# Attention into two feed-forward layers: the weighted sums of a unit's last two groups done together

**Profiler page.** The page is one execution under the profiler, slowest core; times in us unless marked ns, Lnnn a source line. Parts: engine busy times, 40 slices in busy tenths (PEclk is TensorE's granted clock), DMA queues, the critical chain, the costliest instruction groups (busy, mean ns, idle before and its releaser), DMA issues.

```text
span 1178.8 us, 24895 instructions
## 1 busy us (share of the span) xinstructions
PE 1105.8 (94%) x7703; PEld 873.2 (74%) x7703; DVE 924.5 (78%) x3453; ACT 739.0 (63%) x1817; POOL 603.5 (51%) x704
## 2 busy tenths in 40 slices
PE   5567899999999999999999999999999999999997
PEld 2344777777688778768877876888977788888886
DVE  6999999999999888999988899993168655536341
ACT  5667886787678567767856876873453444535331
POOL 5798887766766665776666567662000111111211
PEclk9877999999999999999999999999999999999999
DMA  7302011200002110000211000000071365326301
GB/s 244 88 9 64 8 26 26 51 25 7 7 16 54 26 45 16 7 8 16 62 24 40 16 7 7 23 9 1 18 286 32 135 230 193 135 84 229 138 29 42
DMA packets 84009, 73.06 MB, mean 62 GB/s; under 512 B 60518, under 2 KB 64614, under 8 KB 83888
## 3 DMA queue, kind: packets, MB, share of 16 engines
q1 hardware_dynamic: 77712, 56.11, 15.3%
q0 software_dynamic: 3520, 10.75, 2.7%
q10 hardware_dynamic: 2656, 4.74, 1.1%
HBM read 62.14 MB, written 10.22 MB: 61 GB/s over the span
## 4 chain that ended last, share of the span: by engine, by line
PE 81%; DVE 9%; issue 4%; ACT 3%; SPq 1%; DMA 0%; POOL 0%; ACTq 0%; DVEq 0%; POOLq 0%
PE mlp L713 21%; PE mlp L704 17%; PE pv_ps L681 6%; PE sc L652 6%; PE tp L661 4%; PE tp L849 4%; DVE top L1221 3%; PE tp L850 3%; PE tp L853 3%; PE sc L822 3%; PE sc L831 3%; PE sc L823 3%; DVE larger_of L1230 3%; PE prep_ps L625 2%; PE mlp L806 2%
## 5 line engine op out<-in xcount | busy, mean ns | idle before, releaser
L538 POOL TENSOR_TENSOR probs<-scores,probs 128x576 f32<-128x576 f32 x144 | 204.0, 1416 | 205.7 <-ACT probs L959 205.6
L713 PE MATMUL mlp<-g,wout 128*128 128x320 f32 (+1 forms) x1024 | 275.7, 412 | 0.0
L1221 DVE MAX8 top<-larger_of 128x8 f32<-128x288 f32 x576 | 247.0, 449 | 4.5 <-ACT negmax L966 2.0
L713 PEld LDWEIGHTS mlp<-g,wout 128*128 128x128 f32 x1024 | 185.8, 190 | 61.6 <-issue 19.5
L1230 DVE MATCH_REPLACE8 larger_of<-top,larger_of 128x288 f32<-128x288 f32 x432 | 189.2, 443 | 0.0
L704 PE MATMUL mlp<-x_h,win_h 128*128 128x256 f32 (+1 forms) x512 | 165.0, 322 | 12.0 <-ACT mlp L1032 10.1
L704 PE MATMUL mlp<-x_h,win_l 128*128 128x256 f32 (+1 forms) x512 | 152.6, 298 | 0.0
L704 PE MATMUL mlp<-x_l,win_h 128*128 128x256 f32 (+1 forms) x512 | 152.4, 298 | 0.0
L952 ACT COPY scores<-sc 128x288 f32<-128x288 f32 x288 | 102.9, 403 | 55.3 <-PE sc L652 47.6
L1221 DVE MAX8 top<-smaller_of 128x8 f32<-128x288 f32 x288 | 131.7, 457 | 0.0
L982 ACT COPY probs_t<-tp 128x640 f32<-128x640 f32 x144 | 98.8, 686 | 48.2 <-PE tp L662 46.7
(11 more groups left out here) (226 smaller groups left out, 2135.0 us busy)
## 6 DMA issues: line engine op xcount, KB each, us to landing
w_exp<-in_moe_w SPq DMA_DIRECT2D x16, 2048.0 KB, 13.2
raw_q<-in_q SPq DMA_DIRECT2D x64, 64.0 KB, 2.1
raw_k<-in_k SPq DMA_DIRECT2D x32, 128.0 KB, 2.3
vals<-in_v SPq DMA_DIRECT2D x32, 128.0 KB, 2.4
g<-in_moe_w_in SPq DMA_DIRECT2D x8, 512.0 KB, 5.0
wout<-in_moe_w_out SPq DMA_DIRECT2D x1, 4096.0 KB, 17.1
x_rows<-g ACTq DMA_DIRECT2D x12, 256.0 KB, 2.0
x_rows<-g ACTq DMA_DIRECT2D x8, 192.0 KB, 2.1
```

The costliest lines, as they stand in the source:

```text
L538: pool.tensor_tensor(pr, scores[:, T % NSC, :], pr, ALU.subtract).then_inc(mask_done, 1)
L713: mm = pe.matmul(mlp_ps[bank_][:, 0:NB[blk]], wout[:, c, i * P:(i + 1) * P], g[:, c * NB[blk]:(c + 1) * NB[blk]], start=(c == 0), stop=(c ...
L1221: ins = dve.max(ranks(T, half, 8 * r, 8 * r + 8), folds(T, half))
```

**Starting point.**

| | us |
|---|---|
| time, median of 3 runs | 1180.93 (1180.82 to 1182.47) |
| the profiled execution's own time | 1180.56 |
| its span in the profile | 1178.8 |
| TensorE (PE) busy | 1105.8 (94%) |
| VectorE (DVE) busy | 924.5 (78%) |
| ScalarE (ACT) busy | 739.0 (63%) |
| GpSimd (POOL) busy | 603.5 (51%) |
| weighted sums (L681), PE | 103.6 in 1600 matmuls |
| chain of work that ended last, PE's share | 81% |
| the same chain, DVE's and ACT's share | 9% and 3% |

**Reference program.**

```python
# attention: 4 batches, 8 heads, 576 tokens, head size 64
scores = scale * np.matmul(q, k.transpose(0, 1, 3, 2))
kth = np.partition(scores, -32, axis=-1)[..., -32:-31]
scores = np.where(scores >= kth, scores, -1000000000.0)
attn = softmax(scores)                       # over the keys
x = np.matmul(attn, v)                       # to 2304 rows of 512
# dense layer, 512 -> 2048 -> 512
h = x @ w_in
x = np.where(h > 0, h, np.exp(np.minimum(h, 0)) - 1) @ w_out
# eight experts, 512 -> 1024 -> 512: each row goes to one
e = argmax(cosine(x, expert_emb) / tau)
out = gate * (np.maximum(x @ w1[e], 0) @ w2[e])
```

**Change tried.** In units of block 1 the weighted sum of the second group is no longer formed after the fourth tile but after the fifth, straight before that of the tail. Both are written to one bank, to columns 0 to 127 and 128 to 191, and signalled once. So `x_high` and `x_low` take 192 columns at once there, where they took 128 and then 64. The first group of these units and both groups of block 0 are as before. The matmuls are the same in number and shape. The turned probabilities have four buffers instead of three, and `turned` waits for the weighing of the tile four before instead of the group of the tile three before. The counts that other waits use go by weighings (one or two groups) instead of groups.

```diff
@@ -30,6 +30,7 @@
 
     NB = (2 * P, S - 2 * P)
     GPU = (2, 3)
+    WPU = (1, 2)
     TPU = (4, 5)
     SPU = (8, 10)
     PPU = (3, 2)
@@ -105,7 +106,7 @@
         scores = sbuf(first, "scores", [P, NSC, S])
         larger_of = sbuf(first, "larger_of", [P, 4, HS])
         smaller_of = sbuf(first, "smaller_of", [P, 2, HS])
-        probs_t = sbuf(first, "probs_t", [P, 3, NCH * P])
+        probs_t = sbuf(first, "probs_t", [P, 4, NCH * P])
         probs = sbuf(first, "probs", [P, 3, S])
         x2_t = sbuf(first, "x2_t", [P, KD, NB[1]])
         first.close()
@@ -241,8 +242,20 @@
         def starts_group(T):
             return place(T, TPU)[1] % 2 == 0
 
-        def ends_group(T):
-            return place(T, TPU)[1] in (1, 3, 4)
+        def ends_weighing(T):
+            u, t = place(T, TPU)
+            return t == 3 if unit(u)[1] == 0 else t in (1, 4)
+
+        def weighing_of(T):
+            u, t = place(T, TPU)
+            return ahead(u, WPU) + (t > 1 if unit(u)[1] else 0)
+
+        def groups_in(W):
+            u, w = place(W, WPU)
+            first = ahead(u, GPU)
+            if unit(u)[1] == 0:
+                return [first, first + 1]
+            return [first + 1, first + 2] if w else [first]
 
         def first_of(G):
             u, g_ = place(G, GPU)
@@ -261,10 +274,13 @@
             return score_at(group_of(T), 1, head_of(T)) + 1
 
 
-        def x_columns(G):
-            u, g_ = place(G, GPU)
+        def group_columns(G):
+            return P if place(G, GPU)[1] < 2 else TAIL
+
+        def x_columns(W):
+            u, g_ = place(groups_in(W)[0], GPU)
             b, blk, j = unit(u)
-            return j * NB[blk] + g_ * P, P if g_ < 2 else TAIL
+            return j * NB[blk] + g_ * P, sum(group_columns(G) for G in groups_in(W))
 
         def scored_in(s):
             return group_of(s + 2) if s + 2 < NT and starts_group(s + 2) else None
@@ -424,7 +440,7 @@
             def load_vals(b, j):
 
                 if b:
-                    sp.wait_ge(pv_done, ahead(2 * NPAIR * (b - 1) + NPAIR + j, GPU) + GPU[1])
+                    sp.wait_ge(pv_done, ahead(2 * NPAIR * (b - 1) + NPAIR + j, WPU) + WPU[1])
                 for hh in range(2):
                     head = v[b, 2 * j + hh, :, :]
                     sp.dma_start(vals[:, j, 0:FULL, hh * D:(hh + 1) * D],
@@ -662,24 +678,26 @@
                 last = pe.transpose(tp[0:LAST_ROWS, FULL * P:NCH * P], probs[:, T % 3, S - LAST_ROWS:S], ident[:, :])
                 last.then_inc(tr_done, 1)
 
-            def weigh(G):
-
-                u, g_ = place(G, GPU)
+            def weigh(W):
+
+                u, w = place(W, WPU)
                 b, blk, j = unit(u)
-                T = last_of(G)
-                if g_ == 0:
+                if w == 0:
                     wait(pe, v_in[j], 64 * (b + 1))
-                wait(pe, pt_evac, T + 1)
-                wait(pe, xl_done, G)
-                n = P if g_ < 2 else TAIL
-                for c in range(NCH):
-                    for hh in range(2):
-                        of = slice(hh * D, (hh + 1) * D)
-                        at = c * P + (hh * TAIL if g_ == 2 else 0)
-                        buf = (T - 1 + hh if g_ < 2 else T) % 3
-                        rows_ = slice(0, P if c < FULL else LAST_ROWS)
-                        mm = pe.matmul(pv_ps[of, 0:n], vals[rows_, j, c, of], probs_t[rows_, buf, at:at + n],
-                                       start=(c == 0), stop=(c == NCH - 1))
+                wait(pe, pt_evac, last_of(groups_in(W)[-1]) + 1)
+                wait(pe, xl_done, W)
+                to = 0
+                for G in groups_in(W):
+                    T, n = last_of(G), group_columns(G)
+                    for c in range(NCH):
+                        for hh in range(2):
+                            of = slice(hh * D, (hh + 1) * D)
+                            at = c * P + (0 if whole(G) else hh * TAIL)
+                            buf = (T - 1 + hh if whole(G) else T) % 4
+                            rows_ = slice(0, P if c < FULL else LAST_ROWS)
+                            mm = pe.matmul(pv_ps[of, to:to + n], vals[rows_, j, c, of], probs_t[rows_, buf, at:at + n],
+                                           start=(c == 0), stop=(c == NCH - 1))
+                    to += n
                 mm.then_inc(pv_done, 1)
 
             def mlp(mb, m, pos):
@@ -696,7 +714,7 @@
                             wait(pe, win_ls, 2 * (i // 2) + 2)
                         if i == 0:
 
-                            wait(pe, xl_done, ahead(NPAIR * (2 * mb + blk + 1), GPU))
+                            wait(pe, xl_done, ahead(NPAIR * (2 * mb + blk + 1), WPU))
                         k_ = 0
                         for c in range(KD):
                             for wp, xp in ((win_h, x_h), (win_h, x_l), (win_l, x_h)):
@@ -766,8 +784,8 @@
                     mlp(*step)
                 if nxt == 0 and t == 1:
                     prep(u + 1, 2)
-                if 0 <= back < NT and ends_group(back):
-                    weigh(group_of(back))
+                if 0 <= back < NT and ends_weighing(back):
+                    weigh(weighing_of(back))
             def last_turn(c):
                 pe.wait_ge(mlp_free[c % 2], LAST_DOWN[c])
                 for i, (off, n) in enumerate(ROWS[1]):
@@ -978,17 +996,17 @@
 
                 wait(act, tr_done, T + 1)
 
-                wait(act, pv_done, group_of(T - 3) + 1 if T >= 3 else 0)
-                act.copy(probs_t[:, T % 3, :], tp[:, 0:NCH * P]).then_inc(pt_evac, 1)
-
-            def x_high(G):
-
-                wait(act, pv_done, G + 1)
-                b, blk, j = unit(place(G, GPU)[0])
-                if b and j == 0 and place(G, GPU)[1] == 0:
+                wait(act, pv_done, weighing_of(T - 4) + 1 if T >= 4 else 0)
+                act.copy(probs_t[:, T % 4, :], tp[:, 0:NCH * P]).then_inc(pt_evac, 1)
+
+            def x_high(W):
+
+                wait(act, pv_done, W + 1)
+                b, blk, j = unit(place(W, WPU)[0])
+                if b and j == 0 and place(W, WPU)[1] == 0:
                     for par in range(2):
                         wait(act, mlp_done[par], uses(b - 1, par, LAST_HIDDEN[blk][par], len(MLP_POSITIONS)))
-                at, n = x_columns(G)
+                at, n = x_columns(W)
                 act.copy(x_h[blk][:, at:at + n], pv_ps[:, 0:n]).then_inc(xh_done, 1)
 
 
@@ -1067,8 +1085,8 @@
                     prep(u + 1, t // 2)
                 if 0 <= s - 1 < NT:
                     bias(s - 1)
-                if 0 <= s - 5 < NT and ends_group(s - 5):
-                    x_high(group_of(s - 5))
+                if 0 <= s - 5 < NT and ends_weighing(s - 5):
+                    x_high(weighing_of(s - 5))
                 if 0 <= s - 2 < NT:
                     drop(s - 2)
                 for step in mlp_steps(s, 0):
@@ -1257,11 +1275,11 @@
                 wait(dve, weighted, T - 3)
                 dve.reciprocal(rowrec[:, T % 4:T % 4 + 1], rowsum[:, T % 4:T % 4 + 1]).then_inc(rec_done, 1)
 
-            def x_low(G):
-
-                blk = unit(place(G, GPU)[0])[1]
-                at, n = x_columns(G)
-                wait(dve, xh_done, G + 1)
+            def x_low(W):
+
+                blk = unit(place(W, WPU)[0])[1]
+                at, n = x_columns(W)
+                wait(dve, xh_done, W + 1)
                 dve.tensor_tensor(x_l[blk][:, at:at + n], pv_ps[:, 0:n], x_h[blk][:, at:at + n].bitcast(F32),
                                   ALU.subtract).then_inc(xl_done, 1)
 
@@ -1269,7 +1287,7 @@
                 new = s if s < NT else None
                 old = s - 1 if 0 <= s - 1 < NT else None
                 summed = s - 3 if 0 <= s - 3 < NT else None
-                weighed = group_of(s - 5) if 0 <= s - 5 < NT and ends_group(s - 5) else None
+                weighed = weighing_of(s - 5) if 0 <= s - 5 < NT and ends_weighing(s - 5) else None
                 if new is not None:
                     wait(dve, larger_done, new + 1)
 
```

**Forecast.** The prediction took VectorE as the limit early in the loop and TensorE later; about 1.4 us from entries and 0.5 us from VectorE made about 1.9 us saved, giving 1179.0 us, range 1174.5 to 1183.5.

**After the run.** Slower: a run takes 1.1% more time than it did.

The changed kernel takes 1194.39 us (median of 4 runs, 1192.07 to 1196.49) against 1181.03 us before (1180.82 to 1182.47): 1.011 times as long, 95% interval 1.009 to 1.013. The profiled execution took 1194.53 us, its span is 1192.8 us, 14.0 us above the span before. The prediction was 1179.0 us.

A forecast was written before the change was run, and what follows sets the result against it.

The forecast's parts named there:

- It removes 16 entries, one for each unit of block 1: TensorE, block 1: 16 entries into a weighted sum go, at 0.09 us each, about 1.4 us on the path.
- The early part: First units of block 1, where VectorE is full: its saved subtraction time counts, about 0.5 us.
- The 16 entries into a sum: TensorE in block 1: each removed entry into a weighted sum saves 0.09 us, together about 1.4 us.
- The gains: Block 1: VectorE saves 134 ns a unit, 2.1 us in all, ScalarE 108 ns; only about 0.5 us counts.
- The fourth buffer: Turned probabilities: a fourth buffer takes away a wait that already had slack; no gain in time was put on it.
- The way to the other side that I gave: Second group's 1.31 us sum fills the tail's slot, delaying scores and VectorE: 0.3 us per unit, 1185.5 us; slower by over 0.2%: 0.20.

**Why the prediction was wrong.**

The prediction said 1179.0 us, 0.17% faster; the kernel came out at 1194.39 us, 1.1% slower. The main cause: sums were moved away from places in TensorE's order where they covered a wait. In two of the four units of block 0 in each batch, a first group's sum stood between the turn of the next unit's last keys and the scores that need them copied. Without it TensorE stands there for 1.02 us, because ScalarE does the two instructions of a dense-layer step (0.44 and 0.47 us) before that copy. In the second batch the granted clock fell twice more as well, at about 1.57 us a time. With the sums put back into the old slots and everything else of the change kept, the kernel took 1180.41 us.

- **"It removes 16 entries, one for each unit of block 1": this step failed.** The diff merges block 0's two groups as well. With block 0 alone merged the kernel took 1192.1 us, with block 1 alone 1185.91, against 1181.95 beside them. The part of the diff that I had not read was most of the result. It was not all: block 1 alone is the change as I understood it, and its 1185.91 us, too, lie outside the range of 1174.5 to 1183.5 us.
- **What the sum covered was not asked: this step failed for either block.** I counted what an entry into a sum costs and not what runs on other engines meanwhile. From 205 to 840 us, scores waited 7.2 us for the copy of the keys instead of 1.1. The sizes add up: in block 0 of the third and of the fourth batch there are two new waits of 1.02 us and a smaller one of about 0.15 us, together 2.2 us, and these stretches grew by 2.0 and 2.1 us; in the second batch the clock fell twice more as well, 2.2 + 2 x 1.57 = 5.3 us, and that stretch grew by 5.1 us. That the waits made the clock fall there is not shown: the same waits in the third batch brought no fall more than before. With the turn and copy of the keys moved earlier, and the sums still together, the time was 1183.88 us: 10.5 us came back.
- **The early part.** Up to 205 us VectorE sets the pace, and the prediction saw only a gain of 0.5 us for it there. The trace shows a loss of 6.2 us: without the sum of block 1's second group in front of them, scores at 136.40 us waited 2.42 us for VectorE where they had waited 1.18, scores of block 0 at 43.6 and 63.5 us got waits of 1.1 us for the keys that they had not had, TensorE ran 0.96 instead of 1.00 of full clock from 120 to 205 us, and VectorE, which had been busy for 84.80 of those 85 us, was busy for 82.41. The sums in their old slots undo all of this. How much of the 6.2 us is the longer waits and how much the clock was not separated: with block 0 alone merged the delay at that point was 1.6 us, with block 1 alone 2.6 us, which do not add up to it. The wait for VectorE, first before, then after:

```profile
134.08 0.70 PE L652 MATMUL sc<-k_t,q_t 64*64 64x288 f32 x4 [1.18 <-DVE larger_of L1217]
136.40 0.70 PE L668 MATMUL sc<-k_t,q_t 64*64 64x288 f32 x4 [2.42 <-DVE larger_of L1235]
```

- **The 16 entries into a sum (1.4 us, the largest term): of the right kind, and small.** Two sums in a row took 2.34 us (272.87 to 275.21), apart 1.25 and 1.24 us (251.37 to 252.62 and 262.98 to 264.22 before). From the second batch on the stretches of block 1 became shorter by 0.1, 0.1 and 1.0 us. No run measured this term alone.
- **The gains: right in size, nearly worthless.** VectorE's subtraction over 192 columns took 339 ns, as estimated (341). But one copy for two groups, with the sums in their old slots, gave 0.9992 times the time (0.9982 to 1.0002), no difference clear of the noise. The Trainium skill, page "Perfetto Trace Analysis", section "Optimizing Scalar/DVE Operations", says that grouping such operations can help "if the engine is saturated". That run's trace agrees with the condition: up to 209 us, with VectorE busy for 84.73 of the 85 us from 120 to 205, it came 0.5 us ahead, the 0.5 us that I had put there; behind that, with TensorE busy for 101.83 of the 105 us from 205 to 310, it gained nothing more. One trace shows this, and 0.5 us is less than the runs are apart.
- **The fourth buffer: right.** It did neither good nor harm; it is in the kernel that took 1180.41 us.
- **The way to the other side that I gave (a more uneven TensorE, at 1185.5 us) had the direction and not the mechanism.** I feared the slot that the sum goes into. It was the slot that it leaves: with the burst of 40 matmuls kept and only the keys turned earlier, 10.5 of the 13.4 us were gone. The price was also too low: 4.6 us against 13.4 (and 16 times 0.3 us on the time before is 1185.7, not 1185.5).
- **TensorE does not step around a wait.** At 260.85 us the next dense-layer matmuls came only behind the waiting scores (261.59). The Trainium skill, page "TensorE: Matmul & The Clock Gate", section "Step-by-step: what each phase is for", says that matmuls stay in program order and only weight loads are pulled ahead; the trace agrees, with 1.02 us of idle time.

Left open: with block 1 alone merged the runs lie between 1178.8 and 1187.58 us, and why they spread so far was not found. The time goes roughly with the mean granted clock, which was 0.978 in the fastest run and 0.961 in the slowest, but what made the clock differ is not shown. One trace of it shows the loss in batch 0, at the start of batch 1 and after the loop. What decides whether the clock falls behind a given wait is open as well.

**What to carry to other kernels.**

When work is moved on an engine that runs in order, ask what it was covering where it stood: look at the instructions before and behind it, and whether the second needs another engine's answer to the first. If a filler has to go, start that exchange earlier; here moving one turn and its copy ahead of a step of the dense layer recovered 10.5 of 13.4 us. And read every constant of a diff for every kind of unit that it governs before pricing anything.

**What the hardware showed that I had not expected.**

A short wait on a nearly full TensorE costs more than the profile counts as waiting. With nothing but the sum and the turn of the keys swapped in TensorE's list, the waits for the keys from 205 us on grew by 1.8 us (2.9 against 1.1), and the delay of the tiles in that time by 3.8 us (2.0 us at tile 34, 5.8 us at tile 142). The clock is not the reason: in that time it fell twice in either kernel (0.98 from 420 to 520 and from 630 to 730 us before, 1.00 and 0.97 with the swap). At one of the six places the dense layer's matmuls on both sides of the exchange start 2.92 us apart (253.66 to 256.58) where it was 2.24 us (251.02 to 253.26): 0.68 us more, of which the profile counts 0.30 us as waiting.

Short waits can stand before a fall of the clock, but they do not settle it. After a wait of 1.02 us and, some 5 us later, one of 0.85 us the granted clock fell to 0.57 over the next 4 us and the same work took 1.57 us longer; after the same two waits a batch later it stayed at 1.00.

A lower mean clock is not by itself a cost: runs of the kernel with the sums in their old slots had 0.967 and 1180.13 us, or 0.978 and 1181.32 us. In its trace the clock is 0.67 from 30 to 120 us, against 0.77 before, and the tiles are on time, since VectorE sets the pace there:

```profile
30.00:120.00 90.00, 61.09 (x413) 39.26 (x412) 87.06 (x365) 60.50 (x152) 76.51 (x81) 0.67 0.19 51
```

VectorE is busy for 87.06 of these 90 us; before it was 86.92.
